# Attention, a soft mixture of experts and a squared-ReLU layer: the bias product one step earlier, and two buffers exchanged

**Profile.** How to read it: one execution, slowest core, us unless ns; L and a number is a source line. 1 busy time by engine, 2 the same in 40 slices (tenths; PEclk the granted TensorE clock), 3 DMA queues, 4 the chain that set the end, 5 groups by cost and what they waited for, 6 DMA issues and landing times.

```text
span 469.7 us, 12263 instructions
## 1 busy us (share of the span) xinstructions
PE 434.8 (93%) x5187; PEld 328.1 (70%) x5187; DVE 255.3 (54%) x456; ACT 199.5 (42%) x367; POOL 2.8 (1%) x14
## 2 busy tenths in 40 slices
PE   2678989898999899999799999999999999999996
PEld 1456666665533468887688888888888888888885
DVE  2246777775520169883744464446444644464443
ACT  1236575756111248553344444444444444444441
POOL 2000000000000000000000000000000000000000
PEclk9969999999999999999899999999999999999999
DMA  8989999999999970000200020002000200020002
GB/s 329 388 318 399 415 402 418 415 416 430 381 419 434 414 322 2 0 1 1 90 1 0 1 89 0 0 0 89 0 0 0 89 0 0 0 89 0 1 1 89
DMA packets 13844, 75.71 MB, mean 161 GB/s; under 512 B 1792, under 2 KB 1920, under 8 KB 11136
## 3 DMA queue, kind: packets, MB, share of 16 engines
q1 hardware_dynamic: 13824, 75.44, 39.8%
HBM read 69.14 MB, written 6.29 MB: 161 GB/s over the span
## 4 chain that ended last, share of the span: by engine, by line
PE 83%; DVE 5%; DMA 5%; ACT 3%; issue 3%; SPq 0%; DVEq 0%; ACTq 0%
PE pair L995 19%; PE pair L996 19%; PE pair L997 19%; PE pair L986 5%; DMA ring<-in_w_in 4%; PE pair L738 3%; PE pair L915 3%; PE pair L747 3%; PE pair L755 2%; PE pair L769 2%; PE pair L778 2%; PE pair L939 2%; PE pair L863 1%; ACT xT L342 1%; PE pair L800 1%
## 5 line engine op out<-in xcount | busy, mean ns | idle before, releaser
L995 PE MATMUL pair<-wo_hi,g_hi 128*128 128x512 f32 x384 | 151.8, 395 | 2.5 <-DVE y_out L690 2.5
L996 PE MATMUL pair<-wo_lo,g_hi 128*128 128x512 f32 x384 | 151.4, 394 | 0.0
L997 PE MATMUL pair<-wo_hi,g_lo 128*128 128x512 f32 x384 | 150.3, 391 | 0.0
L674 DVE TENSOR_TENSOR sqr<-relu 128x512 f32<-128x512 f32 x96 | 66.4, 691 | 105.8 <-ACT relu L437 105.6
L437 ACT ACTIVATE relu<-pair 128x512 f32<-128x512 f32 x96 | 57.4, 598 | 156.1 <-PE pair L986 152.2
L995 PEld LDWEIGHTS pair<-wo_hi,g_hi 128*128 128x128 f32 x384 | 72.4, 189 | 19.8 <-DVE y_out L690 3.2
L997 PEld LDWEIGHTS pair<-wo_hi,g_lo 128*128 128x128 f32 x384 | 72.6, 189 | 16.6
L996 PEld LDWEIGHTS pair<-wo_lo,g_hi 128*128 128x128 f32 x384 | 72.5, 189 | 16.2
L678 DVE TENSOR_TENSOR g_lo<-sqr,g_hi 128x512 fp32r<-128x512 f32 x96 | 66.5, 693 | 4.9 <-DVE sqr L674 0.8
L440 ACT ACTIVATE g_hi<-relu 128x512 fp32r<-128x512 f32 x96 | 61.0, 636 | 3.1
L986 PE MATMUL pair<-comb,wh 128*128 (+1 forms) x96 | 38.5, 403 | 0.0
(11 more groups left out here) (111 smaller groups left out, 308.2 us busy)
## 6 DMA issues: line engine op xcount, KB each, us to landing
qkT<-in_qk SPq DMA_DIRECT2D x16, 876.0 KB, 6.8
v_win<-in_v SPq DMA_DIRECT2D x16, 780.0 KB, 8.6
ring<-in_w SPq DMA_DIRECT2D x5, 2048.0 KB, 14.3
ring<-in_w SPq DMA_DIRECT2D x12, 768.0 KB, 8.3
w_first<-in_w SPq DMA_DIRECT2D x3, 2048.0 KB, 15.0
out<-y_out SPq DMA_DIRECT2D x24, 256.0 KB, 2.1
ring<-in_w SPq DMA_DIRECT2D x4, 1024.0 KB, 11.5
ring<-in_w_out SPq DMA_DIRECT2D x4, 1024.0 KB, 21.0
```

What stands on the lines that cost most here:

```text
L674: nc.vector.tensor_tensor(sqr[:, f % 2], relu[:, f % 2], relu[:, f % 2], ALU.mult).then_inc(sqr_ready, 1)
L995: nc.tensor.matmul(bank[t][:], g_hi[:, f % 4, cols], wo_hi[:, f], start=(f == 0), stop=False)
L996: nc.tensor.matmul(bank[t][:], g_hi[:, f % 4, cols], wo_lo[:, f], start=False, stop=False)
L997: last = nc.tensor.matmul(bank[t][:], g_lo[:, f % 4, cols], wo_hi[:, f], start=False, stop=(f == KF - 1))
```

**Old kernel.**

| what | value |
| --- | --- |
| median of 3 runs | 470.47 us (468.82 to 472.52) |
| profiled execution, own time | 471.57 us |
| its span | 469.7 us |
| TensorE busy (PE) | 434.8 us, 93% |
| VectorE busy (DVE) | 255.3 us, 54% |
| ScalarE busy (ACT) | 199.5 us, 42% |
| mean granted TensorE clock | 0.984 |
| load rate from 136 to 148 us | 430 GB/s |
| load rate from 156 to 170 us | 420 GB/s |
| products of the last step of the first block | start 220.06, 220.30, 220.53 us |
| the first up-projection ends (ScalarE reads it) | 127.16 us |
| bias copy on VectorE | 222.95 us, for 0.69 us |
| one column sum on VectorE | 0.68 us |

**Computes.**

```python
x = attention(q, k, v, mem_k, mem_v)            # 3072 x 512, chunks of 32 tokens
logits = x @ phi                                # 3072 x 32
slot_input = softmax(logits, 0).T @ x           # 8 experts x 4 slots x 512
h = np.maximum(slot_input[e] @ w1[e], 0.0)      # w1: 8 x 512 x 1024
slot_out[e] = h @ w2[e]                         # w2: 8 x 1024 x 512
x = softmax(logits, 1) @ slot_out
r = np.maximum(x @ w_in, 0.0)                   # w_in: 512 x 2048
y = (s * (r * r) + b) @ w_out                   # w_out: 2048 x 512
```

**Modification.**

- w2's fourth piece goes where x was, and waits until the last read of x is done. The experts' small tiles hid, eout and hidT, which were there, go to the place of the first half of w1's first piece, where w2's fourth piece was.
- The pieces of w_out are turned by two places within their ring slot. Pieces 0 and 1 then wait for the third down-projection, pieces 2 and 3 for the last transposes of the experts' outputs.
- The bias product is issued after the step before the last one of the first block instead of after the last. The column sums run one step ahead, b_mat is made three steps before the end, and VectorE copies the bias after the next block's first step.

```diff
--- before.py
+++ after.py
@@ -125,11 +125,14 @@
     w2_first = sb("w2_first", [P, 3, HSLOT], base=[region])
     assert 3 * HSLOT * 4 <= x_at - region
     e = [x_at]
-    hid = sb("hid", [P, 2, 512], base=e)
-    eout = sb("eout", [P, 2, 512], base=e)
-    hidT = sb("hidT", [P, EXP // 2, 4, P], base=e)
+    w2_fourth = sb("w2_fourth", [P, HSLOT], base=e)
     eoutT = sb("eoutT", [P, FK, SLOTS], base=e)
     assert e[0] <= x_at + XB * NT * P * 4
+    first_up = [ring_at]
+    hid = sb("hid", [P, 2, 512], base=first_up)
+    eout = sb("eout", [P, 2, 512], base=first_up)
+    hidT = sb("hidT", [P, EXP // 2, 4, P], base=first_up)
+    assert first_up[0] <= ring_at + 4 * HSLOT
     r = [ring_at + 2 * 4 * SLOT]
     y_out = sb("y_out", [P, TT, 512], base=r)
     bias = sb("bias", [P, 512], base=r)
@@ -209,7 +212,8 @@
 
 
         flat = ring[:].rearrange("p r s -> p (r s)")
-        w2_at = [w2_first[:, i] if i < 3 else flat[:, (i - 3) * HSLOT:(i - 2) * HSLOT] for i in range(EXP)]
+        w2_at = [w2_first[:, i] for i in range(3)] + [w2_fourth[:]]
+        w2_at += [flat[:, (i - 3) * HSLOT:(i - 2) * HSLOT] for i in range(4, EXP)]
         w_in_at = flat[:, 5 * HSLOT:7 * HSLOT]
         W_OUT = 0
         WH_PIECES = [(0, 0, 256), (0, 256, 256)] + [(g, 0, 512) for g in range(1, 4)]
@@ -273,13 +277,20 @@
                 if i == 1:
 
                     sp.wait_ge(attn_made, 2 * UNITS)
-                if i >= 3:
+                if i == 3:
+
+                    sp.wait_ge(slot_made, B + 1)
+                if i > 3:
                     sp.wait_ge(hid_made, (i - 3) // 2 + 1)
                 sp.dma_start(w2_at[i], w2[i]).then_inc(w2_loaded[i], 16)
             def load_out(i):
 
-                sp.wait_ge(eout_made, (2, 2, 3, 3)[i])
-                sp.dma_start(ring[:, W_OUT, i * 2048:(i + 1) * 2048], w_out[i]).then_inc(wo_loaded[i], 16)
+                if i < 2:
+                    sp.wait_ge(eout_made, 3)
+                else:
+                    sp.wait_ge(eoutT_made, EXP // 2)
+                at_col = (i + 2) % 4 * 2048
+                sp.dma_start(ring[:, W_OUT, at_col:at_col + 2048], w_out[i]).then_inc(wo_loaded[i], 16)
 
             load_out(0)
             for f in range(FK):
@@ -441,7 +452,7 @@
 
             def wo_high(f):
                 act.wait_ge(wo_loaded[f // 4], 16)
-                nc.scalar.activation(wo_hi[:, f], raw[:, f], ACT.Copy).then_inc(wo_hi_ready, 1)
+                nc.scalar.activation(wo_hi[:, f], raw[:, (f + 8) % KF], ACT.Copy).then_inc(wo_hi_ready, 1)
 
             act.wait_ge(eout_made, 2)
             for f in range(4):
@@ -680,7 +691,7 @@
 
             def wo_low(f):
                 dve.wait_ge(wo_hi_ready, f + 1)
-                nc.vector.tensor_tensor(wo_lo[:, f], raw[:, f], wo_hi[:, f].bitcast(F32), ALU.subtract
+                nc.vector.tensor_tensor(wo_lo[:, f], raw[:, (f + 8) % KF], wo_hi[:, f].bitcast(F32), ALU.subtract
                                         ).then_inc(wo_lo_ready, 1)
 
             def y_copy(n):
@@ -691,10 +702,10 @@
                                                    in1=bias[:], op0=ALU.mult, op1=ALU.add).then_inc(y_ready, 1)
 
             def column_sum(f):
-                first = raw[:, 0] if f == 1 else colsum[:]
+                first = raw[:, 8] if f == 1 else colsum[:]
                 if f > 1:
                     dve.wait_ge(colsum_ready, f - 1)
-                nc.vector.tensor_tensor(colsum[:], first, raw[:, f], ALU.add).then_inc(colsum_ready, 1)
+                nc.vector.tensor_tensor(colsum[:], first, raw[:, (f + 8) % KF], ALU.add).then_inc(colsum_ready, 1)
 
             for f in range(4):
                 wo_low(f)
@@ -707,14 +718,19 @@
                 else:
                     wo_low(f)
                 low(f, f)
-                if f >= 4:
-                    column_sum(f)
-
-            dve.wait_ge(const_loaded, 32)
-            nc.vector.tensor_copy(b_mat[:], b_col[:].to_broadcast([P, P])).then_inc(bmat_ready, 1)
+                if f == 4:
+                    dve.wait_ge(wo_loaded[1], 16)
+                    column_sum(4)
+                if 4 <= f < KF - 1:
+                    dve.wait_ge(wo_loaded[(f + 1) // 4], 16)
+                    column_sum(f + 1)
+                if f == KF - 3:
+                    dve.wait_ge(const_loaded, 32)
+                    nc.vector.tensor_copy(b_mat[:], b_col[:].to_broadcast([P, P])).then_inc(bmat_ready, 1)
+
+            low(KF, 0)
             dve.wait_ge(bias_made, 1)
             nc.vector.tensor_copy(bias[:], bank[7][:]).then_inc(bias_ready, 1)
-            low(KF, 0)
             dve.wait_ge(bias_ready, 1)
             y_copy(0)
             low(KF + 1, 1)
@@ -1012,7 +1028,7 @@
                         pe.wait_ge(wo_lo_ready, f + 1)
                     pe.wait_ge(lo_ready, n + 1)
                     output(f, blk * TT if f == 0 else None)
-                    if first and f == KF - 1:
+                    if first and f == KF - 2:
                         pe.wait_ge(colsum_ready, KF - 1)
                         pe.wait_ge(bmat_ready, 1)
                         nc.tensor.matmul(bank[7][:], b_mat[:], colsum[:], start=True, stop=True
```

**Outcome.** The kernel now needs 0.68% less time.

The changed kernel takes 467.66 us (median of 20 runs, 464.64 to 469.59), the kernel before 470.74 us (20 runs, 466.82 to 474.13). The ratio is 0.9932, with a 95% interval of 0.9915 to 0.995: 3.2 us less, 2.4 to 4.0. The profiled execution took 467.81 us, with a span of 466.0 us, 3.7 us under that of before.

A forecast was written before the change was run, and what follows sets the result against it. The prediction took TensorE to bound the kernel nearly everywhere, with the change acting at two places where it waits; 470.5 - 1.4 - 2.6 - 1.7 = 464.8 us, range 462.8 to 467.2 us.

The forecast's parts named there:

- hole in the load queue: Load queue, 126 to 130 us: only 270 of 420 GB/s moved; starting w2's fourth piece near 121 us saves 1.4 us.
- wait at the end of the first block: TensorE waits from 221.90 to 225.69 us for the copy out of y; the earlier bias product saves 2.6 us.
- low clock behind it: After that wait, some nine products from 226.52 us run at half the granted clock; without the wait, 1.7 us goes.
- strongest way to the other side: Queue runs dry before w_out's first load, giving back up to 4.5 us; clock still falls at a boundary, 1.7 us: 471.0 us.

The follow-up runs named there:

- the buffers alone: Whole change with the last-layer edits taken back, leaving new buffers and load order, against the kernel before: 471.69 us against 471.16 us, ratio 1.0021.

**Why the prediction was wrong.**

- **The outcome.** 464.8 us was forecast, from 462.8 to 467.2 us, and faster by over 1%. Measured were 467.66 us, a ratio of 0.9932 (0.9915 to 0.995): faster, but by 0.7%, and 0.5 us above the range. Of the three terms, 1.4 us (hole in the load queue), 2.6 us (wait at the end of the first block) and 1.7 us (low clock behind it), the first gave nothing.

- **The main cause of the gain is the new order at the end of the first block: the bias product one step earlier, and VectorE's next step ahead of the bias copy.** The forecast of 2.6 + 1.7 = 4.3 us held in every trace. From the product with the last piece of w_in to the end, three traces without it show 300.8 to 300.9 us and five traces with it 296.3 to 296.5 us. With the product one step earlier, the bias copy ends at 221.3 us, TensorE's wait for the first copy out of y (2.54 us in the row, 2.6 us in the forecast) is gone, and no product runs at half the clock behind it. With this part alone the kernel took 467.01 us against 471.16 us. How the gain is shared by the two moves is not shown, as no run has one without the other. The trace of before bounds VectorE's order alone: VectorE stood idle for 6.45 us ahead of the bias copy at 222.95 us, and did the two instructions of the next step between it and the first copy out of y, from 223.56 to 224.89 us. Done in the idle time, they would have taken about 1.3 of the 2.54 us off, by this estimate; the rest needed the earlier product.

- **The clock.** Before, TensorE stood still for 2.54 us, and from 226 to 231 us a clock of 0.66 was granted, the mean of a stretch at half (1.2 GHz) and one at full speed (2.4 GHz). Without the wait it is 1.00 in the same window. By the Trainium skill, "TensorE: Matmul & The Clock Gate", Part 1: The HAM clock gate, the array falls to half its clock when it goes idle, and sustained work brings it back. The traces agree at this place: all three with the wait have the low clock behind it, none of the five without. They differ from the rule from 162 to 166 us, where the clock fell in four traces with TensorE idle for no more than 0.4 us at a time; there the measurement decides.

- **The step that failed: the prediction held that w2 keeps the load queue full until its last piece frees the fourth down-projection, so that the 4.5 us by which w_out's first piece is issued later would be covered.** The start of that down-projection was near the forecast 155.1 us: the last piece of w2 was there at 155.4 us and it started at 155.53 us, in a trace that ran 0.61 us late. (With the buffers alone w2 was there at 153.5 us already, and TensorE came to it without a wait at 154.84 us.) But most of the DMA engines were out of work before that. The rate was 107 GB/s from 152 to 154 us, and the next load was issued only at 153.33 us, when the third down-projection was done. Until 156 us 2.6 us of transfer were lost, against 1.4 us won by the earlier fourth piece of w2. The landing of the last piece says only when the last DMA engine is done, and not how long all of them have work. By the Trainium skill, "DMA: Bandwidth & Descriptors", Why a DMA increments its semaphore by 16 and not by 1, a load is split over engines that finish independently, and its semaphore is full only with the last of them. The trace agrees: from 152.5 to 153.5 us the DMA engines were busy for 0.16 to 0.23 of the time, at 66 to 98 GB/s, and the last of w2 was there only at 155.4 us.

- **What bounds the stage now.** The third down-projection starts the first piece of w_out, w_in stands behind it, and the last piece of w_in is used 16.0 to 16.3 us after that issue in four traces. So it no longer matters how early w2's fourth piece is loaded: with that piece held back to the first up-projection again, the product with the last of w_in came 45.51 us after the first up-projection, as against 45.50 us with the change. With the buffers and the load order changed and the last layer left as it was, the kernel took 471.69 us against 471.16 us (ratio 0.9998 to 1.0044), where 1.4 us less had been forecast. The delay itself was named in the prediction, as its strongest way to the other side; what failed was the judgement that it was covered.

- **Most of the forecast 1.4 us can be had, but in another order of loads.** With the first two of w_in's four pieces put ahead of w_out's first one, where their issue at 136.40 us waits for no computation, the rate stays at 414 to 422 GB/s through 152 to 156 us, the last of w_in lands 1.6 us sooner than before and its product comes 1.2 us sooner, both counted from the first up-projection, and the kernel took 465.90 us, a ratio of 0.9888 (0.9851 to 0.9925) to before, against 0.9932 (0.9915 to 0.995) for the change. These intervals just overlap, so it is the trace that shows the gain of this order. 465.90 us is near the 464.8 us forecast.

- **Why 2.6 us lost against 1.4 us won cost the last piece of w_in almost nothing.** From the rates, the loads as a whole end near 170 + 5 x 287/420 = 173.4 us before (287 GB/s from 170 to 175 us) and, with 408 GB/s up to 175 us and 25 GB/s over the next 5 us, near 175.2 us after: 1.2 us later once the 0.6 us are taken off, which is the difference of the two holes. Before, though, the last three pieces of w_out were queued at 150 us, and some of their bytes moved ahead of w_in's last ones; after, two of them are queued only after the transposes of the experts' outputs. That this is what evened out the last piece of w_in is argued from the issue times and not shown by a run of its own.

- **What stays open: 1.2 us between the traces and the medians.** The parts of the traces add up to 4.3 us, the medians to 3.1 us. The time ahead of the first up-projection, whose instructions are the same in both kernels, lay between 120.36 and 124.78 us in eight traces, early where the granted clock from 20 to 60 us was 0.96 and late where it was 0.85 to 0.91. The load rate went with it, 410 and 411 GB/s against 378 to 383, and which of them leads is not shown. Two runs of the kernel before differed by 4.0 us on one chip. Both early starts fell to kernels with the old buffers and load order. With them and an early start the stretch from the first up-projection to the last of w_in was 44.4 and 44.7 us instead of 45.4. The new buffers were never traced with an early start, though one run with w_in's two pieces ahead took 462.42 us, 3.5 us under its median. So it is possible that the new buffers cost up to 1 us there, as is mere chance in the first stage. A range built on one trace left this spread out.

**What to carry to other kernels.**

When a change makes a load wait for something later, compare its new issue time with the moment at which the queue's rate falls in windows of half a microsecond, and not with the landing of the last load ahead of it: here the rate fell 3 us sooner. Filling a hole early in a full queue may be worth nothing when a later load is tied to a computation, as it was here; putting loads that wait for nothing ahead of the one that waits was the cure in this kernel. A product made once, whose result is needed at a block's end, can be made a step earlier, and here its wait was worth its length plus the slow clock behind it.

**What the runs showed of the hardware.**

- In four traces (the change twice, its buffers and load order without the new order of the last layer, and the change with w_in's first two pieces ahead) TensorE worked nearly without a break up to the fourth down-projection, and the granted clock fell to 0.57 to 0.60 from 162 to 166 us, with TensorE idle for no more than 0.4 us at a time in the 10 us before. In the other four, with waits of 0.8 to 1.9 us ahead of the fourth down-projection, it stayed at 1.00. In these windows of the kernel after (window in us, its length, busy time of PE, PEld, DVE, ACT and POOL, granted clock, DMA share, GB/s) TensorE was busy all or most of the time:

```profile
160.00:162.00 2.00, 1.51 (x12) 1.25 (x11) 0.47 (x9) 1.89 (x4) 0.00 (x0) 1.00 1.01 426
162.00:164.00 2.00, 1.79 (x10) 0.66 (x11) 2.00 (x4) 0.00 (x0) 0.00 (x0) 0.71 1.03 434
164.00:166.00 2.00, 2.00 (x12) 0.65 (x11) 2.00 (x4) 0.00 (x0) 0.00 (x0) 0.50 1.00 418
```

So the fall behind a long wait, as at the end of the first block, is not the only one, and a kernel with less waiting can have it too. What sets it off stays open. Where TensorE waited for w_in's last piece behind it (0.78 us with the change), it cost nothing.

- The load queue's end is slow. These windows of the kernel after, with the same columns, show the last bytes of w2 trickle in at 98 and 66 GB/s from 152.5 to 153.5 us, where 393 GB/s were moved in the microsecond up to 152 us. The last window may hold bytes of the next load, which was issued at 153.33 us:

```profile
151.00:152.00 1.00, 1.00 (x16) 0.33 (x12) 0.00 (x0) 0.00 (x0) 0.00 (x0) 1.00 0.93 393
...
152.50:153.00 0.50, 0.50 (x8) 0.00 (x0) 0.00 (x0) 0.00 (x0) 0.00 (x0) 1.00 0.23 98
153.00:153.50 0.50, 0.50 (x7) 0.30 (x3) 0.00 (x0) 0.16 (x1) 0.00 (x0) 1.00 0.16 66
153.50:154.00 0.50, 0.50 (x6) 0.50 (x6) 0.00 (x0) 0.43 (x1) 0.00 (x0) 1.00 0.23 98
```

The full rate was back only at 156 us (442 GB/s in the microsecond from there).
